# Two layers of experts: the low parts of the second layer's down-projection weights move from VectorE to GpSimd

## What was changed

The four subtractions for `w2` of each round are issued by GpSimd, behind its gathers of the expert's rows and ahead of its stores of the second and third tile. They count on a semaphore of their own, `low2_done`; `low_done` now counts the four units of `w1` alone. The calls of `weight_lows` for units 4 to 7 on VectorE do nothing.

```diff
+        low2_done = sem("low2_done")
...
+            def second_lows(r):
+                for u in range(W2U):
+                    pool.wait_ge(high_done, (W1U + W2U) * r + W1U + u + 1)
+                    c = 2 * u
+                    low, high, whole = (w[:, r % 2, c:c + 2, :].rearrange("p c f -> p (c f)") for w in (w2l, w2h, w2_at))
+                    g.tensor_tensor(low, whole, high.bitcast(F32), ALU.subtract).then_inc(low2_done, 1)
+
...
                     for t in range(GT):
                         gather_second(r, t)
+                    second_lows(r)
                 if q >= 0:
                     store_second(q, 1)
                     store_second(q, 2)
...
-                    pe.wait_ge(low_done, (W1U + W2U) * q + W1U)
+                    pe.wait_ge(low_done, W1U * (q + 1))
...
-                    pe.wait_ge(low_done, (W1U + W2U) * q + W1U + part + 1)
+                    pe.wait_ge(low2_done, W2U * q + part + 1)
...
             def weight_lows(r, units):
                 for u in units:
+                    if u >= W1U:
+                        continue
                     dve.wait_ge(high_done, (W1U + W2U) * r + u + 1)
-                    if u < W1U:
-                        low, high, whole = (w[:, r % 2, u, :] for w in (w1l, w1h, w1_at))
-                    else:
-                        c = 2 * (u - W1U)
-                        low, high, whole = (w[:, r % 2, c:c + 2, :].rearrange("p c f -> p (c f)") for w in (w2l, w2h, w2_at))
+                    low, high, whole = (w[:, r % 2, u, :] for w in (w1l, w1h, w1_at))
                     tt(low, whole, high.bitcast(F32), ALU.subtract).then_inc(low_done, 1)
```

## What the kernel has to compute

```python
def _moe2_ref(x, w_gate, w1, w2):
    N, D = x.shape                      # 3072, 512
    E = w_gate.shape[1]                 # 8
    cap = N // E                        # 384
    logits = x @ w_gate
    order = np.argsort(-logits.flatten())
    ...                                 # greedy: a row goes to the first expert with room
    for e in range(E):
        mask = assigned == e
        h = np.maximum(x[mask] @ w1[e], 0.0)     # w1[e]: 512 x 1024
        out[mask] = h @ w2[e]                    # w2[e]: 1024 x 512
```

## Baseline

| | |
|---|---|
| time, median of 3 (lowest, highest) | 1024.88 us (1023.1, 1025.88) |
| the profiled execution's own time; its span | 1022.8 us; 1021.1 us |
| busy: TensorE, VectorE | 889.8 us (87%), 668.8 us (66%) |
| busy: ScalarE, GpSimd | 307.7 us (30%), 287.8 us (28%) |
| low parts of the second layer's weights, L1752 | 64 of 1220 ns, 77.9 us |
| late one-hots on GpSimd, L680 | 96 of 824 ns, 77.6 us |
| one round with a search (668 to 717.5 us) | 49.5 us: TensorE 46.05, VectorE 38.58, GpSimd 17.11 busy |

### Profiler output for the unedited kernel

How to read it: one execution, slowest core, us unless ns; L and a number is a source line. 1 busy time by engine, 2 the same in 40 slices (tenths; PEclk the granted TensorE clock), 3 DMA queues, 4 the chain that set the end, 5 groups by cost and what they waited for, 6 DMA issues and landing times.

```text
span 1021.1 us, 21157 instructions
## 1 busy us (share of the span) xinstructions
PE 889.8 (87%) x7011; PEld 726.3 (71%) x7012; DVE 668.8 (66%) x1938; ACT 307.7 (30%) x630; POOL 287.8 (28%) x390
## 2 busy tenths in 40 slices
PE   4899999974599999999999832799999999998998
PEld 3787778763488888888888621677786868686887
DVE  5767466648566666666666668687877778784450
ACT  2554445434422222222222101223232323234331
POOL 5843324201001111111111104051506060606321
PEclk9999999975699999999999955699999999999999
DMA  9795859381501111111111004142424242336110
GB/s 190 117 180 110 163 106 169 92 258 31 177 22 42 41 41 41 41 41 45 45 44 41 15 22 166 34 181 61 179 77 158 93 154 101 128 124 218 62 63 31
DMA packets 46141, 99.76 MB, mean 98 GB/s; under 512 B 7264, under 2 KB 19600, under 8 KB 45952
## 3 DMA queue, kind: packets, MB, share of 16 engines
q1 hardware_dynamic: 27344, 61.64, 21.4%
q0 software_dynamic: 8048, 26.30, 8.6%
q10 hardware_dynamic: 10688, 11.01, 5.3%
HBM read 79.33 MB, written 19.61 MB: 97 GB/s over the span
## 4 chain that ended last, share of the span: by engine, by line
PE 63%; DVE 21%; issue 5%; POOL 4%; DMA 4%; ACT 3%; DVEq 0%; ACTq 0%; POOLq 0%
PE bank L826 27%; PE bank L984 9%; PE bank L970 6%; PE bank L734 3%; PE bank L931 3%; POOL slot_hot L680 3%; PE bank L715 3%; DVE w_low L1752 2%; DMA q_eye<-in_q 2%; PE bank L775 2%; PE bank L854 2%; DVE hl L1742 2%; PE bank L752 2%; PE bank L724 2%; DVE xl L1756 2%
## 5 line engine op out<-in xcount | busy, mean ns | idle before, releaser
L680 POOL TENSOR_SCALAR slot_hot<-iota_l,mlo 128x128 bf16<-128x128 f32 x96 | 77.6, 824 | 194.0 <-DVE mlo L1724 194.0
L1495 DVE SCALAR_TENSOR_TENSOR bank<-y,wg 128x512 f32<-128x512 f32 x192 | 126.7, 722 | 4.9 <-ACT y L1188 2.2
L970 PE MATMUL bank<-xh,w_high 128*128 128x384 f32 x256 | 91.3, 357 | 8.6 <-DVE xl L1756 7.2
L626 POOL DMA_INDIRECT y_rows<-y,sidx x24 | 24.0, 1001 | 230.7 <-DVE bank L1495 230.7
L826 PE MATMUL bank<-w_high,xh 128*128 (+1 forms) x200 | 83.4, 417 | 6.0 <-DVE gates L1477 3.3
L826 PE MATMUL bank<-w_high,hh 128*128 x192 | 79.2, 412 | 10.8 <-DVE hl L1484 10.8
L970 PE MATMUL bank<-xh,w_low 128*128 128x384 f32 x256 | 86.7, 338 | 0.0
L970 PE MATMUL bank<-xl,w_high 128*128 128x384 f32 x256 | 86.6, 338 | 0.0
L1108 ACT ACTIVATE hh<-bank 128x512 fp32r<-128x512 f32 x48 | 26.1, 596 | 199.9 <-PE bank L854 199.9
L984 PE MATMUL bank<-w_high,hh 128*128 128x512 f32 x192 | 83.7, 436 | 0.0
L826 PE MATMUL bank<-w_low,xh 128*128 (+1 forms) x200 | 80.9, 404 | 0.0
(11 more groups left out here) (313 smaller groups left out, 1908.1 us busy)
## 6 DMA issues: line engine op xcount, KB each, us to landing
w_landed<-in_moe_w SPq DMA_DIRECT2D x16, 2048.0 KB, 10.5
va<-in_v_win SPq DMA_DIRECT2D x16, 585.0 KB, 7.0
raw_w<-in_moe_w SPq DMA_DIRECT2D x4, 2048.0 KB, 11.7
k_raw<-in_k SPq DMA_DIRECT2D x16, 384.0 KB, 10.2
q_eye<-in_q ACTq DMA_DIRECT2D x16, 384.0 KB, 7.6
x_rows<-x ACTq DMA_DIRECT2D x12, 384.0 KB, 12.0
wg<-in_moe_w_gate SPq DMA_DIRECT2D x1, 2048.0 KB, 26.9
x_rows<-x SPq DMA_DIRECT2D x4, 387.0 KB, 8.4
```

The lines of the kernel that those rows point to most:

```text
L626: pool.indirect_dma_start(out=dst[:, :], out_offset=bass.IndirectOffsetOnAxis(ap=sidx[:, 0:1], axis=0), in_=(y if rows is None else rows)[ ...
L680: last = g.tensor_scalar(slot_hot[:, j, :], iota_l[:, :], mlo[:, j:j + 1], None, ALU.is_equal)
L970: last = mm(bank[HIDDEN[n % 3]][:, 0:CAP], w[:, q % 2, c, f], a[:, c, :], start=c == 0 and t == 0, stop=c == KC - 1 and t == 2)
L1495: stt(bank[6 + e % 2][:, :], y[:, 0:DM], 1.0, wg2[:, e, :], ALU.mult, ALU.mult, accum_out=y[:, DM + e:DM + e + 1]).then_inc(l2_out, 1)
```

## On the chip

The kernel now needs 2.6% more time.

The kernel with the change takes 1053.8 us (median of 4 executions, 1046.22 to 1068.47) against 1023.99 us before: slower, ratio 1.0263 with an interval from 1.0215 to 1.031. The ratio leaves out one disturbed execution (1068.47 us) that the median holds. The profiled execution took 1047.7 us, its span is 1046.0 us.

The account below looks back on a forecast made before the run. It took TensorE to be close to its limit, so little more than 2 us a round could return; 8 us at five turns, 2.4 us before `full` and some 0.4 us in each of two rounds summed to about 11 us: 1014 us, 1007 to 1023.

Parts of the forecast that it names:

- the relief of VectorE: Four subtractions of 1.22 us a round taken from VectorE; claimed to gain about 11 us in sum.
- the 1.4 us wait for `ge` at five turns: TensorE's longest wait for `ge`, at turns with a search on both sides; claimed to vanish, main part of 8 us.
- a shorter wait before it: TensorE's wait for `hl` at the same five turns; 0.2 us claimed each, counted within the 8 us.
- the step before `full`: The fourth subtraction of a round, on VectorE before `full`; its removal claimed 0.4 us in six rounds, 2.4 us.
- The price on GpSimd: Four operations of 1,024 elements a round on GpSimd, estimated at 3 us each, 12 us in all, with nothing waiting.
- two small comparisons: GpSimd's comparisons of 128 and 24 elements, 609 and 336 ns; gave 2.6 ns an element, hence 3 us an operation.
- up to about 5.5 us an operation nothing waits: GpSimd's slack before its next one-hots and the down-projection; claimed no engine waits up to that length an operation.
- The rival: GpSimd's two-operand streams hinder VectorE's digit steps, 744 to 757 us: 3 us in seven rounds, about 1035 us; slower 0.11.

## Looking back

### Why the prediction was wrong

**The cause.** The prediction was a gain, 1014 us; the kernel took 1053.8 us. While GpSimd subtracts, VectorE's instructions that take both operands from SBUF stand still until GpSimd's instruction ends. In each of six rounds with a search the first subtraction falls on `thr` and the second on one of the two `ge` of one digit step; `thr` and the two `ge` go from 0.17 and 0.63 us to 1.47 and 2.72 us. The next low part of an expert's rows comes that much later, TensorE waits 3.6 us for it where it waited 0.25 us, and then works at the lower clock for some 7 us or more. With the low parts made by neither engine the kernel took 1006.45 us, 0.9893 of the kernel before; with GpSimd making them 1.0263. GpSimd's four instructions a round thus cost 1.0263 / 0.9893, 3.7% or 38 us, and the relief of VectorE paid 11 us of it back.

**What a round lost.** It lasts 54.2 us (723.96 to 778.15 us) against 48.16 us without the low parts, 6.0 us more. TensorE's busy time is 48.12 against 45.80 us for the same 410 matmuls, 2.3 us, put down to the lower clock; the other 3.7 us is time in which it stood. It is the shortest of these rounds: the others took 54.7 to 56.6 us. No run took the clock away by itself, so its share is read from traces and not from an experiment. Two rounds side by side bear it out. In the kernel after, one with the same waits but a mean clock of 0.88 in place of 0.94 lasted 2.4 us longer. With the subtraction in four pieces, one round stayed at 1.00 throughout and still lasted 3.1 us more than without low parts: the delay costs by itself, and the clock comes on top.

**The relief of VectorE: right in sum, partly by luck.** The prediction summed up 11 us from the 1.4 us wait for `ge` at five turns, a shorter wait before it, and the step before `full`. With the low parts left out altogether the kernel gained 10.9 us, and the longest wait for `ge` was 0.4 us. But the parts differ. A turn and its step before `full` were to give 2.0 us a round; the rounds came 1.35 us sooner, and the wait for `full` stayed at 1.9 us in four rounds, so the 0.4 us put on it did not come. In the two profiled executions another 4.6 us lay in the first round of the second layer (49.0 against 44.4 us, both at a mean clock of 0.70), which no term of the sum named.

**The price on GpSimd: right in size, wrong in kind.** The estimate was 3 us an operation from two small comparisons, and "up to about 5.5 us an operation nothing waits". It took 2.56 us, and TensorE nowhere waited for its results. Work of that length did no harm by being late: multiplying by 1.0 in the same places, 11.74 us of GpSimd in a round, took 1007.49 us, 0.9894 of before. The step that failed is the one that priced GpSimd's instruction by its length and its deadline alone, and so put at nothing in the sum what it does to VectorE. It measured 3.4 us on VectorE in the first digit step it falls on, a wait of 3.6 us for TensorE, and 38 us in the kernel.

**The rival was named, and given too little.** The prediction's strongest way to the other side was that two-operand streams of GpSimd hinder VectorE's serial digit steps: 3 us in each of seven rounds, 1035 us, with 0.11 for any slowdown. The mechanism was the right one for the subtraction, though a second operand isn't what it takes. Its size was guessed well: 3.4 us on VectorE a round from the first two subtractions (1.30 us on `thr`, 2.09 us on `ge`), in six rounds and not seven. But the fall of the clock came on top, so that a round lost 6.0 us. And the trace of before already had a sign of it, the other way round: GpSimd's one-hots took 0.60 us each by the median, but 2.07 us where VectorE's own one-hots, with two operands in SBUF, ran for 1.76 us, and 3.21 us where a subtraction of 1.22 us followed those. The prediction doesn't mention it.

**What exactly holds VectorE up.** Five forms of GpSimd's instruction ran over the same digit step. A subtraction (two operands) stretched `thr` to as much as 2.13 us and `ge` to 2.45 us. In four pieces of 128x256 the longest were 0.54 and 0.88 us, and the kernel took 1.0123 of before in place of 1.0263, so the hold is one instruction long. A copy of 128x2048 in 1.89 us stretched `thr` to 1.29 us and the kernel took 1.0036 of before; a memset almost as long (1.81 us), in the same places, left it at 0.17 us, and the kernel took 0.9912. So it is the reading, and one operand can be enough. The Trainium skill, SBUF — State Buffer, section "Who interferes with whom", says this: VectorE with two inputs in SBUF contends with a GpSimd instruction that reads SBUF and not with one that only writes, and the loser waits for the whole instruction. The copy, the memset and the pieces agree. The multiplication by 1.0 does not: it reads SBUF for 2.76 us, yet `thr` never took over 0.18 us and no `ge` over 0.53 us from 700 us on, as with no work on GpSimd; one `ge` before that took 1.17 us. GpSimd's one-hots, the same kind of instruction on 128x128, leave `thr` (0.17 us) and the two `ge` (0.63 us) alone in the kernel before. Here the measurement decides. Why it is let off is open; it reads 0.37 elements a ns, the copy 1.08, the subtraction 0.80 by its mean, and no run varied the rate within one operation, or the operation at one rate.

**Which subtractions.** With the first two of a round on GpSimd and the last two left out, the kernel took 1.0262 of before, as much as with all four. The later pair stretches `thr` by up to 1.96 us too. That costs TensorE some 1 us of waiting for `ge` a round (5.4 us in four rounds against 1.2 us without the pair), and yet the time is the same, as the clock was lower without it (0.91 against 0.88 to 0.94 in a whole round). Why it was lower is open.

### What to carry to other kernels

Before work goes to GpSimd, list what VectorE runs in the same stretch: if its serial steps take both operands from SBUF, a subtraction or a copy on GpSimd adds up to its own length to the step that it catches. Here memsets, multiplications by a constant and one-hots on GpSimd did VectorE next to no harm, and VectorE's instructions with an operand in PSUM took none. Where it can't be avoided, cut it into short instructions, which took about half of the loss away here. Keep it off the steps that TensorE waits for: the first two subtractions of a round alone made the whole loss, part of it by the clock behind the wait. No run moved the subtractions to another place, so what that would give is not shown.

### What the hardware showed that was not expected

- The multiplication by a constant on GpSimd (2.76 us for 1,024 elements) is slower than its subtraction of two operands (2.38 us by the median) and than its copy (1.89 us for 2,048), and of these three it alone left VectorE's `thr` untouched. Its first instance of a round took 3.52 us where it began under VectorE's subtraction: there GpSimd was the one that waited.
- Between two subtractions whoever comes second waits: those of GpSimd begun under one of VectorE, as at 746.35 us under 746.02 to 747.23 us, took up to 3.14 us in place of 2.38 us.
- After a stretch in which TensorE was busy for 0.59 of 4.2 us its granted clock was 0.50 to 0.56 for the next 5.8 us; after the 1.29 us wait in one round with the copy (757.55 us) it stayed at 1.00. The wait alone doesn't settle it: three of five rounds of that run, with the same wait, had a mean clock of 0.93 to 0.97.
